# The first batch of a fused attention and feed-forward kernel: folded weights earlier, the third group's last stages later

## What was changed

In `head` the first `build` moves ahead of the third group's `back`, and the first two groups' `norm2` ahead of it. `turn2` of the third group and `cut_a` of the second half leave `head` and become the first things in slot 0 of round 0, after that slot's `hidden`. All engines follow, since all go through the same list. No step is added or removed.

```diff
         stage("exp2", 0, 0), stage("back", 0, 1)
-        stage("exp2", 0, 1), stage("back", 0, 2)
-        stage("norm2", 0, 0), stage("exp2", 0, 2), stage("norm2", 0, 1), stage("turn2", 0, 0)
+        stage("exp2", 0, 1), stage("norm2", 0, 0), stage("norm2", 0, 1)
         self.build()
-        stage("norm2", 0, 2), stage("turn2", 0, 1)
+        stage("back", 0, 2), stage("turn2", 0, 0), stage("exp2", 0, 2), stage("norm2", 0, 2), stage("turn2", 0, 1)
         put("cut_a", 0, 0)
-        stage("turn2", 0, 2)
-        put("cut_a", 0, 1)
         put("cut_wo", 0)
...
         if r == 0:
+            at[0][:0] = ("turn2", 0, 2), ("cut_a", 0, 1)
             for f in range(1, FT):
```

## What the kernel has to compute

```python
def sm_attn(qq, kk, vv):
    s = scale * np.matmul(qq, kk.transpose(0, 1, 3, 2))
    s = s - np.max(s, axis=-1, keepdims=True)
    a = np.exp(s)
    a = a / (np.sum(a, axis=-1, keepdims=True) + 1e-09)
    return np.matmul(a, vv)
p_packed = sm_attn(p, k, v)
out = sm_attn(q, p_packed, p_packed)
...
x = out.transpose(0, 2, 1, 3).reshape(4608, 512)
g = x @ w_gate                       # 512 x 1536
x = g * sigmoid(g) * (x @ w_val) @ w_out          # 1536 x 512
h = x @ w_in                         # 512 x 2048
g = np.where(h >= 1, h, np.where(h <= -1, 0.0, (h + 1) ** 2 / 4))
return g @ w_out2                    # 2048 x 512
```

## Where the time went without the edit

| what | before |
|---|---|
| time, median of 3 (lowest to highest) | 1539.25 us (1537.93 to 1539.83) |
| profiled execution, its time / its span | 1537.86 us / 1536.0 us |
| TensorE busy | 1500.3 us, 98% of the span |
| VectorE, ScalarE, GpSimd busy | 58%, 52%, 44% |
| TensorE's granted clock, 20 to 24 us, 24 to 26 us, 26 to 30 us | 1.00, 0.61, 0.50 |
| granted clock, 30 to 32, 32 to 34, 34 to 36, 36 to 38 us | 0.69, 1.00, 0.67, 0.50 |
| granted clock, 38 to 40 us, from 40 us on | 0.98, 1.00 |
| third group of batch 0 on VectorE: reduce, subtract | 0.41, 0.42 us |
| third group of batch 0 on ScalarE: exponential | 0.42 us |
| TensorE idle ahead of the transposes of group 0, of group 2 | 5.04, 3.00 us |
| one matmul of 128x128 by 288 columns to the next, 34.95 us on (half clock) / 38.22 us on (full clock) | 0.24 / 0.13 us |

### Profiler output for the unedited kernel

One profiled execution on the slowest core, in us unless ns is written; L12 is line 12 of the kernel. 1 busy time (PEld: TensorE's weight loads), 2 busy tenths in 40 slices (PEclk: granted clock), 3 DMA queues, 4 the chain that ended last, 5 costly groups with the idle time before them and its releaser, 6 DMA issues.

```text
span 1536.0 us, 27175 instructions
## 1 busy us (share of the span) xinstructions
PE 1500.3 (98%) x10520; PEld 1345.8 (88%) x10520; DVE 888.9 (58%) x1743; ACT 799.6 (52%) x1721; POOL 669.9 (44%) x641
## 2 busy tenths in 40 slices
PE   5999999999999999999999999999999999999999
PEld 3899889989899898999989988888988988998897
DVE  3565665756556565566746565474565547457443
ACT  3534333333333433333376776676667567667665
POOL 1532232312313232233267665565555556556564
PEclk8999999999999999999999999999999999999999
DMA  9524333334332423133142131122103013012101
GB/s 325 171 89 147 118 117 117 114 119 145 119 133 86 151 95 114 56 120 119 32 156 65 40 106 34 42 69 72 39 28 124 28 42 110 28 42 69 42 28 41
DMA packets 151487, 141.74 MB, mean 92 GB/s; under 512 B 9536, under 2 KB 138560, under 8 KB 151360
## 3 DMA queue, kind: packets, MB, share of 16 engines
q1 hardware_dynamic: 151360, 140.01, 27.9%
HBM read 121.11 MB, written 18.87 MB: 91 GB/s over the span
## 4 chain that ended last, share of the span: by engine, by line
PE 89%; ACT 4%; DVE 4%; POOL 1%; issue 1%; DMA 1%; SPq 0%; DVEq 0%; ACTq 0%
PE bank L453 81%; PE bank L537 3%; ACT xh L709 1%; DVE xl L875 1%; PE bank L467 1%; PE bank L504 1%; PE bank L487 1%; DVE g_lo L814 1%; PE bank L476 1%; ACT root L723 1%; PE bank L525 1%; ACT g3h L733 1%; PE bank L514 1%; DVE total L886 1%; POOL wi_lo L956 1%
## 5 line engine op out<-in xcount | busy, mean ns | idle before, releaser
L943 POOL TENSOR_TENSOR yl<-yl_raw,yh 128x288 fp32r<-128x288 f32 x192 | 155.1, 808 | 464.1 <-ACT yh L684 464.1
L965 POOL TENSOR_TENSOR g3l<-g3l_raw,g3h 128x384 fp32r<-128x384 f32 x192 | 206.3, 1075 | 306.3 <-ACT g3h L733 306.3
L886 DVE TENSOR_TENSOR total<-bank,kept 128x384 f32<-128x384 f32 x192 | 106.7, 556 | 321.1 <-ACT kept L716 184.3
L679 ACT ACTIVATE yl_raw<-bank 128x288 f32<-128x288 f32 x192 | 78.9, 411 | 339.7 <-PE bank L453 339.7
L453 PE MATMUL bank<-xh,wi_hi 128*128 128x384 f32 x672 | 228.9, 341 | 11.6 <-DVE total L886 7.0
L453 PE MATMUL bank<-yh,woh 128*128 128x288 f32 x768 | 238.6, 311 | 0.0
L453 PE MATMUL bank<-a_hi,g_hi 128*128 128x288 f32 x768 | 228.9, 298 | 0.0
L453 PE MATMUL bank<-xl,wi_hi 128*128 128x384 f32 x672 | 227.4, 338 | 0.0
L453 PE MATMUL bank<-xh,wi_lo 128*128 128x384 f32 x672 | 226.9, 338 | 0.0
L453 PE MATMUL bank<-a_hi,g_lo 128*128 128x288 f32 x768 | 226.7, 295 | 0.0
L453 PE MATMUL bank<-wo3h,g3l 128*128 128x512 f32 x576 | 226.5, 393 | 0.0
(11 more groups left out here) (87 smaller groups left out, 2947.5 us busy)
## 6 DMA issues: line engine op xcount, KB each, us to landing
w_raw<-w_gate SPq DMA_DIRECT2D x48, 512.0 KB, 3.5
w_raw<-w_val SPq DMA_DIRECT2D x48, 512.0 KB, 4.5
wi_raw<-w_in SPq DMA_DIRECT2D x96, 256.0 KB, 3.2
k_in<-kT SPq DMA_DIRECT2D x16, 576.0 KB, 5.1
q_in<-qT SPq DMA_DIRECT2D x16, 576.0 KB, 7.2
x_scratch<-x SPq DMA_DIRECT2D x16, 576.0 KB, 3.4
out<-o_sb SPq DMA_DIRECT2D x36, 256.0 KB, 2.3
v_in<-v_rows SPq DMA_DIRECT2D x8, 1024.0 KB, 7.4
```

The costliest lines, as they stand in the source:

```text
L679: e.activation(y[s % YH][:, :], bank[j % NBANK][:, 0:HALF], ACT.Tanh, scale=0.5).then_inc(sems["tanh"], 1)
L886: e.tensor_tensor(total[t % 2][:, :], bank[0 if k == 1 else 1][:, 0:TT], kept[(0, 2, 1, 3)[k]][:, :], ALU.add).then_inc(sems["sum"], 1)
L943: e.tensor_tensor(yl[s % YH][:, :], y[s % YH][:, :], yh[s % YH][:, :].bitcast(F32), ALU.subtract).then_inc(sems["yl"], 1)
L965: e.tensor_tensor(gl[t % GR][:, :], ramp_raw[t % GR][:, :], gh[t % GR][:, :].bitcast(F32), ALU.subtract).then_inc(sems["gl"], 1)
```

## On the chip

New time over old: 0.9983, so close to no change.

| what | before | after |
|---|---|---|
| median of 22 runs each (lowest to highest) | 1539.01 us (1537.15 to 1540.8) | 1536.36 us (1533.25 to 1538.51) |
| ratio, 95% interval | | 0.9983 (0.9977 to 0.9990) |
| profiled execution, its time / its span | 1537.86 / 1536.0 us | 1535.95 / 1534.1 us |
| TensorE busy | 1500.3 us | 1499.5 us |

The kernel is 2.65 us faster. The difference of the two profiled spans is 1.9 us, and nearly all of it (1.83 us) is there before 42 us: from the start of the 60 matmuls that follow the second chunk's weights (43.60 us before, 41.77 us after) to the end, the two executions took 1492.4 and 1492.3 us.

A forecast was written before the change was run, and what follows sets the result against it. TensorE was taken to set the pace from the first gated product on. An expected gain of 2.7 us at the second product, with half clock until shortly after the first, gave 1536.6 us, range 1534.9 to 1538.4 us.

The forecast's parts named there:

- A stretch won ahead of the first product should reach the end: From the first gated product on, TensorE is busy nearly throughout and no transfer holds it long, so earlier gains reach the end.
- The first product at about 31.1 us: First gated product's new start along VectorE and ScalarE: group two's sums near 26.3 us, listed links, some 0.3 us hand-overs.
- GpSimd behind the first product and off the path: Third group's GpSimd multiply, which ended at 33.65 us before the change, was to move behind the first gated product.
- The transposes come back behind the product, 0.41 us: On TensorE, the third group's transposes return between the first and second gated products, taking 0.41 us.
- The clock: TensorE's first product takes about 2.9 us at half clock, near 1.6 us at full; second-product gain between 2.0 and 4.2 us.
- The forecast gain at the second product: Second gated product starts 2.7 us earlier, with half clock expected until shortly after the first product.
- The other side: Clock stays low longer and second product waits for third group's late copy or cut; 3 us each, 1542.5 us; slower 0.04.

## Review

### Why the prediction was right, and where its steps were off

**Main cause.** The kernel became 2.65 us faster (ratio 0.9983) because the first chunk's folded weights left the path to the first gated product. Before, that path ran through their matmuls (1.97 us, at 1.2 GHz), their rounding (0.61 us) and their residuals (1.29 us), and only then came the third group's sums, a GpSimd multiply and the transposes. The chain of waits of the kernel before (start us, us, what):

```profile
27.86 1.97 PE bank L537 x16
...
29.85 0.61 ACT g_hi L665
...
30.48 1.29 DVE g_lo L814 x2
31.77 0.34 DVE stat L803
...
33.78 0.41 PE bank L525 x2
```

With this move alone the first product starts 2.54 us earlier, of 3.26 us with the whole change, and the kernel took 1536.92 us against 1539.22 us. Putting the third group's scores, reduce and exponential behind the first two groups' sums and the folded weights gives another 0.67 us, by the marks of the two kernels that differ in this. Putting the third group's last stages behind the product gives nothing on top of that (0.05 us at the first product): with that part undone the kernel took 1535.91 us, no more than with it. Alone it starts the first product 0.93 us earlier and the second 0.25 us, and the kernel took 1537.62 us, which its interval does not tell from no change.

**A stretch won ahead of the first product should reach the end: right.** From the block of 60 matmuls that follows the second chunk's folded weights (43.60 us before, 41.77 us after) the rest took 1492.4 us before and 1492.3 us after, and up to the last gated product, at 757 us, six profiled kernels agree within 0.11 us. TensorE waited for other engines after 31 us only once in the first 60 us, 0.4 us for the second chunk's residuals, as before.

**The first product at about 31.1 us: right in its path, near in its size.** It came at 30.70 us, 0.4 us ahead of the forecast, and 0.24 us of that was an earlier first reduce in that execution. The order of the links was as forecast: residuals 1.14 us (1.29 forecast), the third group's reduce and subtract and its exponential, then the second group's copy 0.61, rounding 0.69 and residual 0.85 us (0.71 forecast). One thing had not been seen: the second group's transposes waited 0.82 us for the bank that the weights' residuals free, and ended just when ScalarE was through with the exponential, so it cost nothing.

**GpSimd behind the first product and off the path: partly wrong.** The forecast let the change put the third group's GpSimd multiply behind the first product. Only that group's transposes and the second half's cut moved there; the multiply stayed ahead (29.32 us, 0.62 us long). It left the chain of waits, but the first half's residual started on VectorE at 29.71 us, while the multiply ran until 29.94 us, and took 0.85 us instead of 0.71 us. With TensorE's pauses filled the multiply ran on 0.36 us into the residual, which took 0.98 us. GpSimd thus cost the path some 0.1 to 0.3 us, an estimate from these durations.

**The transposes come back behind the product, 0.41 us: right.** They took 0.43 us there. What was not asked is whether they had to be moved at all. They would have fitted into TensorE's wait, as the run without that part shows (first product at 10.05 us after the first reduce instead of 10.00 us).

**The clock: right in kind, mis-sized.** The forecast was 2.9 us for a product at the half clock, 1.6 us at full clock, and the half clock "until shortly after the first product". The two prices are twelve times the distance from one matmul to the next (0.24 and 0.13 us) and leave out that the first one stands alone for 0.38 us and the last one runs out in 0.44 us at half clock. The first product took 3.22 us, and the clock rose only in the 36 to 37 us row, so the second one was stretched too (2.36 us, against 1.78 us at full clock). Four pieces stand from the first product on: this product, the third group's transposes, the next batch's 16 score matmuls, and the second product. Measured against the kernel with the pauses filled, the half clock cost the change 2.61 us on them (1.40 + 0.21 + 0.42 + 0.58) and the kernel before 1.36 us (0.57 + 0.19 + 0.42 + 0.18). So the path gave 3.26 us, 0.43 us went to the transposes that now stand behind the first product, 1.23 us to the two products' longer time at half clock (0.83 + 0.40), and 1.59 us reached the 60 matmuls in the profiled pair. The forecast gain at the second product was 2.7 us; the profiled one is 2.24 us, or 2.00 us from the first reduce. The forecast's own terms gave less than 2.7 us too: a first product of 2.9 us instead of 2.39 us takes 0.5 us of it and leaves 2.2 us. That the median gain of 22 runs, 2.65 us, meets the 2.7 us is therefore in part luck. The median gain is also larger than the 1.9 us of the profiled pair. Executions of one kernel do differ in their clock: the mean granted clock of the 22 runs after the change lies between 0.992 and 0.998, and the two runs with the highest, 0.997 and 0.998, are the two fastest (1533.95 and 1533.25 us). Their traces were not taken, so how much of the difference comes from this stays open.

Across the traces of six kernels a fall of the clock is first recorded at quite different points, between 19 and 28 us in five of them and nowhere up to the 60 matmuls with the pauses filled. The record can miss an earlier fall, as the last section shows. The Trainium skill, TensorE: Matmul & The Clock Gate, What's actually happening, says that the gate's observation is not tied to the start of a kernel, so that the same kernel meets it at another point from run to run. The mean clocks of the 22 runs, 0.992 to 0.998, agree that it varies from run to run; where it fell in each they do not show.

**The other side, a clock that stays low longer, and a late copy or cut that holds the second product: the first half happened, the second did not.** The low clock reached into the second product and cost it 0.58 us. The third group's late cut ended on GpSimd at 36.94 us; the second product had started ahead of that, at 35.49 us, and TensorE had no pause from 30.70 to 40.67 us.

### What to carry to other kernels

Where a long chain of small steps stands before the main work, look for independent work that sits in the middle of the chain on any engine, and put it into an earlier pause; that was worth 2.5 us at the first product here and 2.3 us of the kernel's time, while moving steps that already fitted into a wait was worth nothing. Then ask what the pauses do to TensorE's clock: here half the clock over four pieces took 2.61 us, and throw-away transposes in the pauses brought those pieces back to full speed, though the kernel's time moved by only 1.4 us, within overlapping intervals. Small gains of this kind are read from marks in the trace counted from a common event, since the rest of the execution scatters by more than a microsecond.

### What the runs showed of the hardware

**Some instructions of VectorE and GpSimd stop each other.** A 128x16 scalar add on VectorE takes 0.17 us, but 0.58 us where GpSimd's multiply runs. The timeline of the kernel after (start us, us, engine, line, operation; VectorE and GpSimd):

```profile
24.06 0.17 DVE L804 TENSOR_SCALAR stat<-stat 128x16 f32<-128x16 f32 x1
...
25.10 0.58 DVE L804 TENSOR_SCALAR stat<-stat 128x16 f32<-128x16 f32 x1
```

```profile
24.61 1.05 POOL L924 TENSOR_TENSOR a<-a,stat 128x512 f32<-128x512 f32 x1 [22.69 <-DVE stat L806]
...
29.32 0.62 POOL L924 TENSOR_TENSOR a<-a,stat 128x256 f32<-128x256 f32 x1 [2.22 <-DVE stat L806]
```

The second add ends at 25.68 us, as the multiply does (25.66 us). It is on the path in the kernel after; before the change an add of the same length (26.14 us) was not. Not every instruction is stopped: the reduce at 24.44 us took 0.63 us beside the same multiply, and the two residuals of the folded weights, which read from a PSUM bank, took 1.22 us beside the next multiply (25.89 us), no longer than the 1.29 us without one. The other way round, the third group's multiply takes 0.62 us where it comes first, and 1.02 us before the change, where it starts at 32.62 us and VectorE's residual of the first half runs from 32.46 to 33.17 us. The Trainium skill, SBUF — State Buffer, SBUF: two separate sides, calls this an exclusive lock that the first of the two holds for its whole instruction; for the add the trace agrees, with 0.41 us lost.

**The recorded clock can miss a fall.** In the traces of the kernel before, and of the kernels with the weights built earlier alone, with the last stages put back and with the pauses filled, the 32 score matmuls of the second softmax took 682 to 684 ns each (median) at a recorded clock of 1.00; in the trace after, and with the last stages' move alone, the same matmuls took 402 ns at the same recorded clock. So the duration of a known matmul is the better witness, and the 1.00 that the windows give for 17 to 20 us of the kernel before is not to be relied on. The Trainium skill, TensorE: Matmul & The Clock Gate, Seeing it yourself, warns that the gate's trace events are unreliable; these rows agree.
